# Low parts of the expert weights: GpSimd for all experts but the first, VectorE for the first

**Profile.** How to read it: one execution, slowest core, us unless ns; L and a number is a source line. 1 busy time by engine, 2 the same in 40 slices (tenths; PEclk the granted TensorE clock), 3 DMA queues, 4 the chain that set the end, 5 groups by cost and what they waited for, 6 DMA issues and landing times.

```text
span 587.1 us, 9398 instructions
## 1 busy us (share of the span) xinstructions
PE 550.1 (94%) x2971; PEld 456.5 (78%) x2972; DVE 264.3 (45%) x406; ACT 203.6 (35%) x314; POOL 172.6 (29%) x119
## 2 busy tenths in 40 slices
PE   6899999999999999999999974999999999489994
PEld 5788888888888878888887863788888888378883
DVE  3777764544332322233231258445245446954222
ACT  1122344434232222222222272626254638542120
POOL 2544000000000000000000074868448669966100
PEclk8799999999999999999999995999999999989999
DMA  8977343323010000050004054675517465561000
GB/s 165 195 153 151 96 127 107 102 78 90 20 71 1 0 2 1 1 214 0 0 0 143 0 185 130 189 268 184 198 62 276 146 226 196 202 239 54 7 36 2
DMA packets 68239, 63.33 MB, mean 108 GB/s; under 512 B 41231, under 2 KB 50447, under 8 KB 68178
## 3 DMA queue, kind: packets, MB, share of 16 engines
q1 hardware_dynamic: 65570, 55.36, 31.8%
q0 software_dynamic: 2640, 7.61, 3.8%
HBM read 56.40 MB, written 7.60 MB: 109 GB/s over the span
## 4 chain that ended last, share of the span: by engine, by line
PE 87%; DVE 4%; issue 3%; DMA 2%; POOL 2%; ACT 1%; DVEq 0%; SPq 0%; POOLq 0%; ACTq 0%
PE bank L995 22%; PE bank L1074 21%; PE bank L1200 14%; PE bank L1213 14%; PE bank L958 6%; DVE wexp L914 2%; PE bank L1030 2%; PE bank L1039 2%; PE bank L980 2%; PE bank L1019 2%; POOL wexp L426 1%; DMA xs<-x_rows,slot_tok 1%; DMA dmask<-decay_rows 1%; PE bank L1084 1%; DMA lam_sb<-in_lam 0%
## 5 line engine op out<-in xcount | busy, mean ns | idle before, releaser
L995 PE MATMUL bank<-x,win 128*128 (+1 forms) x576 | 139.2, 392 | 0.0
L1074 PE MATMUL bank<-wout,hsplit 128*128 128x512 f32 x576 | 137.4, 389 | 0.0
L1074 PEld LDWEIGHTS bank<-wout,hsplit 128*128 128x128 f32 x576 | 108.1, 188 | 22.5
L995 PEld LDWEIGHTS bank<-x,win 128*128 128x128 f32 x576 | 107.2, 188 | 22.5 <-issue 0.2
L1200 PE MATMUL bank<-wexp,xsT 128*128 x384 | 96.2, 400 | 9.1 <-DVE wexp L914 8.2
L426 POOL TENSOR_TENSOR wexp<-raw_e,wexp 128x1024 fp32r<-128x1024 f32 x8 | 18.9, 2388 | 282.5 <-ACT wexp L539 282.4
L443 POOL TENSOR_TENSOR wexp<-raw_e,wexp 128x1024 f32 x35 | 94.1, 2715 | 11.7 <-ACT wexp L541 10.0
L1213 PE MATMUL bank<-wexp,h2T 128*128 x384 | 95.9, 398 | 1.3 <-DVE h2T L919 1.3
L1200 PEld LDWEIGHTS bank<-wexp,xsT 128*128 128x128 f32 x384 | 72.1, 192 | 24.1 <-issue 9.7
L1213 PEld LDWEIGHTS bank<-wexp,h2T 128*128 128x128 f32 x384 | 70.0, 188 | 14.4 <-issue 1.5
L771 DVE TENSOR_TENSOR hsplit<-sq_h,hsplit 128x512 fp32r<-128x512 f32 x48 | 33.2, 692 | 83.2 <-ACT hsplit L558 83.0
(11 more groups left out here) (148 smaller groups left out, 456.0 us busy)
## 6 DMA issues: line engine op xcount, KB each, us to landing
raw_e<-in_moe_w SPq DMA_DIRECT2D x64, 512.0 KB, 4.0
raw_in<-in_moe_w_in SPq DMA_DIRECT2D x16, 256.0 KB, 3.0
raw_out<-in_moe_w_out SPq DMA_DIRECT2D x16, 256.0 KB, 2.7
qkv<-in_q SPq DMA_DIRECT2D x12, 256.0 KB, 3.3
qkv<-in_k SPq DMA_DIRECT2D x12, 256.0 KB, 4.3
qkv<-in_v SPq DMA_DIRECT2D x12, 256.0 KB, 4.6
x_rows<-y_sb SPq DMA_DIRECT2D x12, 256.0 KB, 2.2
dmask<-decay_rows SPq DMA_DIRECT2D x4, 128.0 KB, 3.5
```

Source lines behind the costliest of these rows:

```text
L995: last = nc.tensor.matmul(bank[kt % 2][:, :], win[:, a, j, kt * P:(kt + 1) * P], x[:, blk, c, j, :], start=(j == 0 and (a, c) == THREE[0]) ...
L1074: last = nc.tensor.matmul(bank[4 + r][:, :], hsplit[:, kt % 2, a, r * P:(r + 1) * P], wout[:, c, kt, :], start=(kt == 0 and (a, c) == THRE ...
```

**Starting point.**

| what | value |
|---|---|
| TensorE busy | 550.1 us, 94% of the span |
| VectorE, ScalarE, GpSimd busy | 45%, 35%, 29% |
| chain of waits, TensorE's share | 87% |
| low part of a piece on GpSimd (L443), mean | 2715 ns, 35 times |
| low part of a piece on GpSimd, expert 0 (L426), mean | 2388 ns, 8 times |
| low part of a piece on VectorE (L914), mean | 2193 ns, 21 times; shortest 1209, longest 11442 |
| scatter L471, gather L433 on GpSimd, mean | 1025 ns, 1088 ns |
| routing: reduction L815 on VectorE | 0.25 us |
| routing: scale operands L887 on VectorE, scale products L1175 on TensorE | 1.03 us, 1.13 us |
| routing: TensorE's wait for the first gathered tile (L958) | 1.40 us |
| TensorE's wait before L1200 for VectorE's L914 | 8.2 us, once |

**Reference program.**

```python
logits = x @ w_gate                      # x: 1536 x 512
e_idx = np.argmax(logits, axis=1)
...
for e in range(E):                       # E = 8
    mask = e_idx == e
    h = np.maximum(x[mask] @ w1[e], 0.0) # w1[e]: 512 x 1024
    ye = h @ w2[e]                       # w2[e]: 1024 x 512
    out[mask] = gate_w[mask, None] * eom[mask, e, None] * ye
```

**Modification.** VectorE makes all eight low parts of expert 0: two at the end of the last block of the dense layer, one after the slot table, one after the scale operands (which now come after the tile tables), four after the slot scales. GpSimd makes all eight of each later expert, four before and four after the tile's gather, and each waits for the one before it. One semaphore counts all low parts.

```diff
-            pool.wait_ge(up_mm, KT * NB)
-            def split_first(i):
...
-            for i in range(PIECES - 2):
-                split_first(i)
...
+            def split_pieces(e, pieces):
+                for i in pieces:
+                    pool.wait_ge(ehi, PIECES * e + i + 1)
+                    pool.wait_ge(elo, PIECES * e + i)
                     cols = slice(i * PW, (i + 1) * PW)
-                    buf = wexp[:, bass.ds((e + 1) % 2, 1), :, :]
+                    buf = wexp[:, bass.ds(e % 2, 1), :, :]
                     nc.gpsimd.tensor_tensor(buf[:, :, 1, cols], raw_e[:, i:i + 1, :], buf[:, :, 0, cols].bitcast(F32),
-                                            ALU.subtract).then_inc(elo_pool, 1)
-
+                                            ALU.subtract).then_inc(elo, 1)
...
             for t in range(RING):
                 gather(t)
-            for i in range(PIECES - 2, PIECES):
-                split_first(i)
...
+                e = pool.value_load(exp_i[0:1, t:t + 1], min_val=0, max_val=E - 1)
                 with pool.If(flag > 0):
-                    split_next(pool.value_load(exp_i[0:1, t:t + 1], min_val=0, max_val=E - 2))
+                    split_pieces(e + 1, range(J))
                 if t + RING < NT:
                     pool.wait_ge(xs_tr, t + 1)
                     gather(t + RING)
...
+                with pool.If(flag > 0):
+                    split_pieces(e + 1, range(J, PIECES))
                 pool.wait_ge(e_y, t + 2)
...
+            def split_first(i):
+                dve.wait_ge(ehi, i + 1)
+                cols = slice(i * PW, (i + 1) * PW)
+                nc.vector.tensor_tensor(wexp[:, 0, 1, cols], raw_e[:, i, :], wexp[:, 0, 0, cols].bitcast(F32),
+                                        ALU.subtract).then_inc(elo, 1)
...
+                if last:
+                    for i in range(2):
+                        split_first(i)
...
-            for part in range(3):
-                nc.vector.tensor_tensor(scale_in[:, part], in_tile[:, :, :], spread(scale_parts[:, part, :]),
-                                        ALU.mult).then_inc(scale_ok, 1)
-
+            split_first(2)
...
             nc.vector.tensor_copy(ends_i[:, :], end_f[:, :]).then_inc(tabs_ok, 1)
-
+            for part in range(3):
+                nc.vector.tensor_tensor(scale_in[:, part], in_tile[:, :, :], spread(scale_parts[:, part, :]),
+                                        ALU.mult).then_inc(scale_ok, 1)
+            split_first(3)
...
-                        with dve.If(flag > 0):
-                            split_piece(e + 1, 0)
...
-                        with dve.If(flag > 0):
-                            split_piece(e + 1, 1)
...
-                        with dve.If(flag > 0):
-                            split_piece(e + 1, 2)
...
+            for i in range(4, PIECES):
+                split_first(i)
...
-                        pe.wait_ge(elo_dve, len(DVE_LO) * e + sum(n < J for n in DVE_LO))
-                        pe.wait_ge(elo_pool, len(POOL_LO) * e + sum(n < J for n in POOL_LO))
+                        pe.wait_ge(elo, PIECES * e + J)
...
-                        pe.wait_ge(elo_dve, len(DVE_LO) * (e + 1))
-                        pe.wait_ge(elo_pool, len(POOL_LO) * (e + 1))
-                        pe.wait_ge(elo_first, PIECES)
+                        pe.wait_ge(elo, PIECES * (e + 1))
```

More of the change, by code:

```diff
@@ L51, in build @@
     PW = (J * F2 + K2 * DM) // PIECES
-    DVE_LO = (0, 2, 5)
-    POOL_LO = tuple(i for i in range(PIECES) if i not in DVE_LO)
     assert B * D == P and J == PAIRS and U * B == BT and NC % U == 0 and H == E and BW == 512
@@ L233, in build @@
         raw_e_in = [sem(f"raw_e_in{i}") for i in range(PIECES)]
-        ehi, elo_first, elo_dve, elo_pool = (sem(s) for s in ("ehi", "elo_first", "elo_dve", "elo_pool"))
+        ehi, elo = sem("ehi"), sem("elo")
         xs_in = [sem(f"xs_in{i}") for i in range(RING)]
@@ L336, in _ @@
             for i in range(PIECES):
-                sp.wait_ge(elo_first, i + 1)
+                sp.wait_ge(elo, i + 1)
                 load_piece(1, i)
@@ L340, in _ @@
                 for i in range(PIECES):
[L342 to L345, removed]
+                    sp.wait_ge(elo, PIECES * (e - 1) + i + 1)
                     load_piece(e, i)
@@ L360, in _ @@
             nc.gpsimd.memset(kv[:, :, :, :], 0.0).then_inc(kv_zero, 1)
-            pool.sem_inc(elo_pool, len(POOL_LO))
             link(nc.gpsimd.memset(ones[:, :], 1.0))
@@ L435, in gather @@
                                         ).then_inc(xs_in[t % RING], 16)
-            def split_next(e):
-                for n, i in enumerate(POOL_LO):
-                    pool.wait_ge(ehi, PIECES * (e + 1) + i + 1)
+            def split_pieces(e, pieces):
+                for i in pieces:
+                    pool.wait_ge(ehi, PIECES * e + i + 1)
+                    pool.wait_ge(elo, PIECES * e + i)
                     cols = slice(i * PW, (i + 1) * PW)
-                    buf = wexp[:, bass.ds((e + 1) % 2, 1), :, :]
+                    buf = wexp[:, bass.ds(e % 2, 1), :, :]
                     nc.gpsimd.tensor_tensor(buf[:, :, 1, cols], raw_e[:, i:i + 1, :], buf[:, :, 0, cols].bitcast(F32),
-                                            ALU.subtract).then_inc(elo_pool, 1)
+                                            ALU.subtract).then_inc(elo, 1)
             pool.wait_ge(slots_ok, 1)
@@ L650, in link @@
                 dve.wait_ge(dve_step, step(ins))
-            dve.sem_inc(elo_dve, len(DVE_LO))
             dve.sem_inc(logit_ok, 1)
@@ L757, in block_logits, with mlp @@
                                         AX.X, ALU.add).then_inc(logit_ok, 1)
-            def mlp(blk, first):
+            def split_first(i):
[3 more added lines that the diff above has]
+                                        ALU.subtract).then_inc(elo, 1)
+            def mlp(blk, first, last):
                 for kt in range(KT):
@@ L785, in _ @@
             attend(NC // U - 1, False, True)
-            mlp(0, True)
-            with dve.Fori(1, NB) as blk:
-                mlp(blk, False)
+            mlp(0, True, False)
+            with dve.Fori(1, NB - 1) as blk:
+                mlp(blk, False, False)
+            mlp(NB - 1, False, True)
             for r in range(BT):
@@ L907, in _ @@
             dve.sem_inc(e_y, 1)
[L909 to L915, removed]
             def low_part(dst, src, hi, hi_done, value, done):
@@ L1183, in _ @@
             keep_clock(4)
-            pe.wait_ge(elo_first, J)
             with pe.Fori(0, LOOPT // RING) as i:
```

**Predicted.** The prediction took VectorE's chain to bound the routing and TensorE the expert tiles, except where three single-tile experts follow each other and weights come late. 589.3 - 2.9 + 11.8 + 1 = 599 us, range 592 to 605.

**After the run.** Run time went up by 1.2%.

The changed kernel takes 595.48 us (median of four, 593.25 to 596.98), against 588.47 us for the kernel before in the same comparison: a ratio of 1.0117 with a 95% interval of 1.0083 to 1.0152, so 7 us slower. The profiled executions have spans of 591.5 and 587.1 us, only 4.4 us apart. The profiled execution of the changed kernel reached its dense layer 2.9 us earlier (70.3 against 73.2 us), ahead of anything that the change touches; up to there TensorE's mean granted clock was 1.00 of full speed in it and 0.93 in the one before. Tiles are counted from 1 here; the prediction counts them from 0, so that its tile 13 is the fourteenth.

The account below looks back on a forecast made before the run.

Parts of the forecast that it names:

- The direction: Whole kernel: predicted slower by over 1% with chance 0.82, within 1% 0.12, faster by over 1% 0.06.
- GpSimd, making eight pieces an expert instead of five, falls behind experts with a single tile: Expert tiles: eight pieces take GpSimd 19.2 us with waits, 21.5 with gather and scatter; one tile does not cover that.
- Three experts with one tile each follow each other, so the stall is three splits long: Expert tiles: three single-tile experts in a row end at about 548 us; the next tile starts 11.8 us later.
- 21.5 us of GpSimd for an expert with one tile: Expert tiles: eight pieces at 2.34 us each, 19.2 us with waits; gather and scatter bring an expert to 21.5 us.
- Two tiles (24.6 us of TensorE) cover GpSimd's work for an expert with two: Expert tiles: GpSimd's 21.5 us for an expert fits within two tiles of TensorE, 24.6 us.
- About 1 us for TensorE restarting at a lower clock: Expert tiles: TensorE restarting at a lower clock may add about 1 us.
- The routing 2.9 us shorter: Routing before the first tile: VectorE's chain about 4.2 us shorter, later scale operands give back about 1.3; 2.9 us less.
- The 11.45 us piece of VectorE goes away: Expert tiles: the one VectorE split of 11.45 us in the chain, beside five unbroken GpSimd pieces, disappears.
- The way to the other side, about 577 us: Single tiles: undisturbed GpSimd keeps up, gaining the 8.2 us stall and the head; faster by over 1%, chance 0.06.

**Why the prediction was right, and where its steps were not.**

The main cause of the slowdown is GpSimd's pace where experts with one tile follow each other. GpSimd needs 23.0 us to make the eight low parts of an expert with one tile, with its gather and scatter, and TensorE needs 12.3 us for the tile. Two such experts in a row leave TensorE waiting 15.2 us for GpSimd (3.70, 3.24, 5.39 and 2.84 us). With half the columns in each GpSimd piece and all else kept, every one of these waits went and the kernel took 573.48 us instead of 595.48. With the later experts' part of the change alone it took 597.65 us, against 587.93 for the kernel before in the same comparison; with the routing part alone, 586.27.

- *The direction, and the 599 us with a range of 592 to 605.* 595.48 us lies in the range, and the kernel is slower, by 1.2% (0.8 to 1.5%). The cause was foreseen, but the number is luck: one single tile too many was counted, which added 9.3 us to the forecast's sum (11.8 for 2.5), and three other terms were about 6 us too small in all. With the count right, the same prices would have come to 589.3 - 2.9 + 2.5 + 1 = 590 us, no change and below the range.
- *GpSimd, making eight pieces an expert instead of five, falls behind experts with a single tile.* Right, and shown by the halved pieces.
- *Three experts with one tile each follow each other, so the stall is three splits long.* Wrong; this is the step that failed. There are two. The third split in the row makes the weights of the last expert, but two tiles run while it is made, and TensorE never waits for it: tile 13 started at 534.35 us, before the fourth of those pieces was done at 538.2. The trace of before left this open, since there the last expert's first pieces were complete when tile 13 started; the prediction took the third single tile as given. With two experts, the prediction's own figures (a start at 484.7 us, 21.5 us per expert, 1.3 us off at the end) give 484.7 + 2 x 21.5 - 1.3 = 526.4 us for the last low part that tile 12 needs and, half a tile of 5.95 us later, 532.4 us for the start of tile 13, only 2.5 us later than before (529.92).
- *21.5 us of GpSimd for an expert with one tile.* Too small: 23.0. The eight pieces were taken from an unbroken group (2.34 us each, with 0.5 us for all waits), but in the changed kernel each waits for the one before it, a gap of 0.27 us at each. Twice 1.5 us makes 3.0 us. Taking the wait out brought an expert to 21.1 us and the kernel to 588.2 us, level with before.
- *Two tiles (24.6 us of TensorE) cover GpSimd's work for an expert with two.* Wrong by a little: 25.8 us of GpSimd against 24.6 of TensorE. With two such experts behind each other the split of tile 10 started 117.2 us after the first expert product instead of 114.8: 2.4 us. Without the wait between pieces it was 115.1.
- *About 1 us for TensorE restarting at a lower clock.* Right in kind, too small: the half tile behind the last wait took 7.6 us (526.78 to 534.35) instead of 5.95, its first products at a granted clock of 0.50: 1.6 us. With the terms above, 2.5 + 2.4 + 3.0 + 1.6 = 9.5 us, against 9.6 measured between the first expert product and tile 13.
- *The routing 2.9 us shorter: 4.2 us of VectorE's chain gained, 1.3 given back by the later scale products.* Right in kind: with GpSimd idle, the two routing operations took 0.25 and 0.26 us instead of 2.40 and 2.28, and the slot table was done 4.15 us earlier. The scale products came later, as foreseen, but gave back 1.9 us (9.42 us from the slot table to the first expert product, 7.51 before). By the traces that leaves 2.2 us; alone it gave a ratio of 0.9955, 2.6 us (1.4 to 3.9). The Trainium skill, page "SBUF — State Buffer", section "Who interferes with whom", says that a VectorE instruction with two SBUF inputs contends with a GpSimd instruction that reads SBUF; the trace agrees for these two, 2.40 us against 0.25 without GpSimd.
- *The 11.45 us piece of VectorE goes away.* It did, and with it TensorE's wait of 8.2 us for it. In the kernel before with a gap of 0.2 us between GpSimd's pieces the piece in the same place took 2.21 us: GpSimd's run beside it had made it long.
- *The way to the other side, about 577 us.* That needs a GpSimd that keeps up with single tiles. Halved pieces gave it, 573.48 us; eight whole pieces of 2.4 us (19.2 us for a tile of 12.3) can't.

What stays open: how much of the loss beyond the waits a steadier clock would give back, since the clock behind the waits was not varied by itself; and why GpSimd's run kept VectorE's piece out at that one place and not at others.

**What to carry to other kernels.**

When a background job moves to one engine, divide its time per unit by the time of the shortest stretch that must cover it, and count the short stretches, since an average over all experts (two tiles each here) hides them; where the trace leaves one open, price both counts. Take the price of a piece from rows with the same waits that the new code will have: 2.34 us in an unbroken group became 2.67 with a wait on its own last piece. And before blaming the work for a long row, look at what ran beside it: VectorE's 11.45 us were 1.2 us of work.

**What the runs showed that was not expected.**

One VectorE subtraction was held up beyond one GpSimd piece. Beside five pieces without a gap (11.68 us, 2.34 each) it took 11.45 us and ended 1.1 us after the last of them; with a gap of 0.2 us between the pieces it got in after one (2.21 us). The missing gap alone doesn't explain it. At six other places among the expert tiles of the kernel before, VectorE got in between two GpSimd pieces that followed each other without a gap, and then GpSimd's next piece took longer. One of them:

```profile
526.91 8.66 POOL L443 TENSOR_TENSOR wexp<-raw_e,wexp 128x1024 f32 x3 [0.59 <-ACT wexp L541]
530.84 2.47 DVE L914 TENSOR_TENSOR wexp<-raw_e,wexp 128x1024 f32 x1
```

Here VectorE's piece was done at 533.31 us, 2.3 us ahead of GpSimd's run. What decides between the two is not shown. The Trainium skill, page "SBUF — State Buffer", section "SBUF: two separate sides", says that whichever of two such instructions starts first has the shared pair of ports for the whole instruction, and the other blocks fully. By that VectorE's subtraction would take one GpSimd piece and its own time at most, an estimate of 2.4 + 1.2 = 3.6 us by the rows here. The trace of the kernel with gaps agrees (longest 3.42 us), and so do these six places; the piece of 11.45 us does not. VectorE's subtractions with one input in PSUM took 0.68 to 0.69 us throughout, beside GpSimd's pieces too.

GpSimd takes 1.97 times as long as VectorE for the same subtraction, 2.40 against 1.22 us for 128 x 1024 elements. The Trainium skill, page "GPSIMD Engine Reference", section "3.1 Elementwise — side-by-side cycle accounting", measured 1.96 for an addition of twice the width; the trace agrees. That alone makes eight pieces on GpSimd longer than a 12.3 us tile (19.2 us).
